# An expert block chosen, gathered and begun inside the last attention pair, with the routing of all other tokens beside it

### What is the reference?

```python
def _attn_ref(q, k, v, w1, b1, w2):
    ...                      # q, k, v: 4 batches, 8 heads, 576 positions, 64 wide
    scores = scores + bias.transpose(2, 0, 1)[None, :, :, :]
    ...
    return np.matmul(attn, v).astype(np.float32)

def _moe_ref(x, w_gate, w1, w2):            # x: 2304 tokens, 512 wide; 8 experts, 1024 wide
    logits = x @ w_gate
    expert_idx = np.argmax(logits, axis=1)
    ...
    gate_w = probs[np.arange(N), expert_idx]
    for e in range(E):
        ...
        h = np.maximum(xe @ w1[e], 0.0)
        ye = h @ w2[e]
        out[mask] = gate_w[mask, None] * ye

def _moe2_ref(x, w_gate, w_val, w_out, rms_g):   # 512 -> 1536 -> 512
    ...
    return (silu * val @ w_out).astype(np.float32)

def reference(**kwargs):
    ...
    x = np.ascontiguousarray(attn_out.transpose(0, 2, 1, 3)).reshape(B * S, H * D)
    x = _moe_ref(x=x, **moe_kwargs)
    return _moe2_ref(x=x, **moe2_kwargs)
```

### What was edited?

A new class `Choice` handles batch 0's first 512 tokens inside the last pair (pair 15): VectorE counts them per expert, picks the most frequent expert and orders up to 288 of its tokens; GpSimd gathers these rows, SyncE loads that expert's weights, and the transposes of the rows are put between pieces of the last pair's value matmuls. The first block's matmuls follow the last attention matmuls directly; `idle` and `fill` are gone. The routing of all other tokens is done between the steps of this block: its VectorE chain is cut at `low(0)` to `low(7)`, its matmuls stand between the `inner` and `outer` steps, and the tokens of the first block are moved out of the way (`away`). All later blocks move up one place; the chosen expert, if it has tokens left, is loaded a second time in its turn.

```diff
                             xp[64 * h:64 * h + 64, u, MIX, h, 0:64]).then_inc(s_st1[u], 16)
 
         def pair(p, u, uses):
+            if isinstance(p, int) and p == NPAIR - 1:
+                e.wait_ge(s_ql, sem.at(s_ql, NPAIR - 1))
+                e.wait_ge(s_kk, sem.at(s_kk, NPAIR - 1))
+                choice.first_weights(e)
+
             def next_bias(slots):
                 if not isinstance(p, int) and u == 1:
                     with e.If(uses % 2 == 1):
...
         each_pair(e, pair)
+        e.wait_ge(s_o, sem.at(s_o, NPAIR))
+        choice.later_weights(e)
         for p in (NPAIR - 2, NPAIR - 1):
             store_first(p, p % 2)
...
                 else:
                     add_logits(it * 2 - 2, 0)
-        e.wait_ge(s_ql, sem.at(s_ql, NPAIR - 1))
-        rt.constants(e)
-        for p in range(NPAIR - 3, NPAIR):
-            add_logits(p, p % 2)
+        e.wait_ge(s_pa, sem.at(s_pa, NPAIR - 3))
+        choice.sums(e)
+        choice.columns(e)
+        rows_stored = (NPAIR - 2) // 2
+        e.wait_ge(s_st0[0], sem.at(s_st0[0], 32 * rows_stored))
+        e.wait_ge(s_st1[0], sem.at(s_st1[0], 64 * rows_stored))
+        choice.gather(e, xd[0:S, :])
+        add_logits(NPAIR - 3, 1)
+        choice.first_lo(e, 0)
+        add_logits(NPAIR - 2, 0)
+        add_logits(NPAIR - 1, 1)
+        choice.later_lo(e)
 
...
                 if isinstance(p, int) and p == 0 and s == MIX:
                     e.wait_ge(s_wg, sem.at(s_wg, 32))
+                if isinstance(p, int) and p == NPAIR - 1 and s == 1:
+                    choice.totals_read(e)
                 if exists(np_):
                     scores(e, np_, nu, nuses, ns, 0)
                 if from_pair(p, 1):
                     values(p - 1, 1 - u, uses - 1 + u, VISITS[s])
+                if isinstance(p, int) and p == NPAIR - 1 and s == 0:
+                    e.wait_ge(s_b, sem.at(s_b, p * TPP + 3))
+                    choice.totals(e)
                 if exists(np_) and ns != MIX:
                     scores(e, np_, nu, nuses, ns, 1)
+                if isinstance(p, int) and p == NPAIR - 1 and s == MIX:
+                    e.wait_ge(s_b, sem.at(s_b, NPAIR * TPP))
+                    choice.places(e)
                 if s == MIX - 1:
                     past_second(e, p, u, lambda: turn_back(p - 2, ot, back_ps))
 
         each_pair(e, pair)
         last = NPAIR - 1
-        values(last, 1, NPAIR // 2 - 1, range(NK))
+        values(last, 1, NPAIR // 2 - 1, range(0, 8))
+        choice.invert(e)
+        values(last, 1, NPAIR // 2 - 1, range(8, 12))
+        e.wait_ge(s_xf, sem.at(s_xf, last - 1))
+        e.wait_ge(s_xs, sem.at(s_xs, last - 1))
+        choice.turn(e, 0)
+        values(last, 1, NPAIR // 2 - 1, range(12, 15))
+        choice.turn(e, 1)
+        values(last, 1, NPAIR // 2 - 1, range(15, NK))
         turn_back(last - 1, ot, back_low)
-        turn_back(last, ot_last, back_ps)
+        choice.turn(e, 2)
+        turn_back(last, ot_last, back_last)
 
...
+                choice.count(e)
+            for s in range(TILES):
                 np_, nu, nuses, ns = next_of(p, u, uses, s)
                 if exists(np_):
...
 
         for h in range(2):
             add_bias(0, 0, 0, 0, h)
         each_pair(e, pair)
+        choice.order(e)
+        choice.indices(e)
+        choice.second_parts(e)
+        choice.x_lo(e, 0)
+        choice.x_lo(e, 1)
         normal(NPAIR - 2, 0, NPAIR // 2 - 1, back_low)
         inverse(NPAIR - 1, 1)
-        normal(NPAIR - 1, 1, NPAIR // 2 - 1, back_ps)
+        choice.x_lo(e, 2)
+        normal(NPAIR - 1, 1, NPAIR // 2 - 1, back_last)
 
...
         for h in range(2):
             exps(0, 0, 0, 0, h)
         each_pair(e, pair)
+        choice.first_hi(e, 0)
+        choice.scale(e, 0)
+        choice.scale(e, 1)
+        choice.x_hi(e, 0)
+        choice.scale(e, 2)
+        choice.x_hi(e, 1)
         keep_out(NPAIR - 1, ot_last)
         normal(NPAIR - 2, 0, NPAIR // 2 - 1, back_low)
-        normal(NPAIR - 1, 1, NPAIR // 2 - 1, back_ps)
+        choice.x_hi(e, 2)
+        normal(NPAIR - 1, 1, NPAIR // 2 - 1, back_last)
 
...
-    def vector(self, e):
+    def vector(self, e, low, first_of_run):
...
         e.tensor_tensor(t0[:, :, :], lg[:, :, :], over_e(mx[:, :]), ALU.subtract).then_inc(self.s_t0, 1)
+        low(0)
...
         e.tensor_scalar(rt.lead[:, :], self.lead_f[:, :], -1.0, float(E), ALU.mult, ALU.add).then_inc(rt.s_lead, 1)
+        low(1)
...
+        tt(dpad[:, 0:CAND], dpad[:, 0:CAND], rt.away[:, :], ALU.add)
+        low(2)
...
         e.wait_ge(self.s_b, sem.at(self.s_b, 1))
+        low(3)
...
+        e.tensor_copy(rt.idx[:, NSUB:SLOTS], self.idx_ps).then_inc(rt.s_idx, 1)
+        low(4)
...
                                 g[:, t:t + NT // 2].unsqueeze(2).to_broadcast([P, NT // 2, NCOL]), ALU.mult).then_inc(self.s_g, 1)
+        low(5)
+        first_of_run()
...
         e.tensor_copy(rt.tabs[:, 96:128], tabf[:, 96:128]).then_inc(rt.s_tab, 1)
+        low(6)
+        low(7)
...
     def sync(self, e, early):
-        sem, ew = self.sem, self.ew
+        sem, ew, rt = self.sem, self.ew, self.rt
+        e.wait_ge(rt.s_lead, sem.at(rt.s_lead, 1))
+        lead = e.value_load(rt.lead[0:1, 0:1], min_val=0, max_val=E - 1)
+
+        def second(c):
+            e.dma_start(ew.raw_of(c), ew.source(c, lead)).then_inc(ew.s_raw[c], 16)
+        second(0)
+        e.wait_ge(self.s_h, sem.at(self.s_h, 4))
+        second(1)
+        second(2)
+        e.wait_ge(ew.s_w, sem.at(ew.s_w, 5))
+        second(3)
+        e.wait_ge(self.s_ixt, sem.at(self.s_ixt, 1))
+        e.dma_start(self.idxd.rearrange("(c p) a -> c (p a)", p=P), self.idxt[:, :]).then_inc(self.s_ixd, 16)
         used, runs = self.used(e), self.runs(e)
         self.all_tables(e)
...
+    def first_tensor(self, e, route, normed):
+
+        sem, ew = self.sem, self.ew
+        between = {2: route.counts}
+        e.wait_ge(self.s_xl, sem.at(self.s_xl, NSUB))
+        for f in range(KF):
+            if f in (0, 4):
+                ew.first_ready(e, f // 2)
+            self.inner(e, 0, 0, f, between.get(f))
+            if f == 0:
+                route.fold(e)
+            if f == 2:
+                normed(e)
+            if f in (2, 6):
+                ew.first_ready(e, f // 2)
+            if f >= 2:
+                self.outer(e, 0, f - 2)
+            if f == 5:
+                route.invert(e)
+        route.gates(e)
+        e.wait_ge(self.s_ixf, sem.at(self.s_ixf, 1))
+        e.transpose(self.banks.x[0][0:SLOTS, 384:384 + P], self.idxf[:, :], self.ident[:, :]).then_inc(self.s_ixp, 1)
+        self.outer(e, 0, 6)
+        e.wait_ge(self.s_ixt, sem.at(self.s_ixt, 1))
+        self.turn(e, 1, 0)
+        self.outer(e, 0, 7)
+        self.turn(e, 1, 1)
+        self.turn(e, 1, 2)
...
+    def first_scalar(self, e, route):
+
+        ew = self.ew
+        self.high(e, 0, 0)
+        route.tails(e)
+        ew.first_hi(e, 2)
+        self.high(e, 0, 1)
+        route.exponents(e)
+        self.high(e, 0, 2)
+        ew.first_hi(e, 3)
+        e.sem_inc(ew.s_hi, 4)
+        self.high(e, 0, 3)
+        self.high(e, 0, 4)
+        route.numbers(e)
+        self.high(e, 0, 5)
+        self.split_hi(e, 0, 0, 0)
+        self.high(e, 0, 6)
+        self.split_hi(e, 0, 0, 1)
+        self.high(e, 0, 7)
+        e.activation(self.warm[:, :], self.rt.eps[:, :], ACT.Sqrt)
+        for s in range(NSUB):
+            self.scale(e, 1, s, self.rt.s_gs)
+        for s in range(NSUB):
+            self.x_hi(e, 1, 1, s)
+        self.split_hi(e, 0, 0, 2)
...
+    def first_vector(self, e, route):
+
+        ew = self.ew
+
+        def second_lo(c):
+            e.wait_ge(ew.s_w, self.sem.at(ew.s_w, 4 + c))
+            ew.lo(e, 1, c, ew.raw_of(c))
+        route.vector(e, lambda f: self.low(e, 0, f), lambda: second_lo(0))
+        e.wait_ge(self.s_ixp, self.sem.at(self.s_ixp, 1))
+        e.tensor_copy(self.idxt[:, :], self.banks.x[0][0:SLOTS, 384:384 + P]).then_inc(self.s_ixt, 1)
+        for s in range(NSUB):
+            self.x_lo(e, 1, 1, s)
+        second_lo(1)
+        route.second_tables(e)
+        second_lo(2)
+        e.wait_ge(self.s_rg, self.sem.at(self.s_rg, 16 * KD))
+
...
+    def sums(self, e):
+        part = self.rt.part[:, 0, 0:CAND, :]
+        e.tensor_tensor(self.lg[:, :, :], part[:, :, 0:E], part[:, :, E:2 * E], ALU.add).then_inc(self.s_sum, 1)
+        e.wait_ge(self.s_sum, 1)
+        e.wait_ge(self.s_v, 1)
+        e.tensor_tensor(self.t0[:, :, :], self.lg[:, :, :], self.over(self.mx[:, :], E), ALU.subtract).then_inc(self.s_sum, 1)
+
+    def count(self, e):
+        lg, wq, oh = self.lg[:, :, :], self.wq[:, :, :], self.oh[:, :, :]
+        e.wait_ge(self.s_sum, 1)
+        self.do(e, e.tensor_reduce(self.mx[:, :], lg, AX.X, ALU.max))
+        self.do(e, e.tensor_tensor(wq, lg, self.over(self.mx[:, :], E), ALU.is_equal))
```

(216 more changed lines are left out.)

358 lines of the change are left out of this document (166 added, 192 removed).

### Where does the old version spend its time?

The page is one execution under the profiler, slowest core; times in us unless marked ns, Lnnn a source line. Parts: engine busy times, 40 slices in busy tenths (PEclk is TensorE's granted clock), DMA queues, the critical chain, the costliest instruction groups (busy, mean ns, idle before and its releaser), DMA issues.

```text
span 1016.5 us, 27755 instructions
## 1 busy us (share of the span) xinstructions
PE 983.2 (97%) x10129; PEld 856.9 (84%) x10130; DVE 773.8 (76%) x1197; ACT 419.4 (41%) x830; POOL 201.6 (20%) x192
## 2 busy tenths in 40 slices
PE   6888999999999999999999999999999999999997
PEld 2357888888888999999999999888888888888996
DVE  8998999999958378574664799786777787767674
ACT  7975666666636365353532433211221122112211
POOL 1035665555404112221210000010010001000101
PEclk9979999999999999999999999999999999999999
DMA  4883867677327656234221800030110001000100
GB/s 152 304 298 147 282 204 285 189 250 252 117 55 263 229 179 219 96 116 157 72 76 57 288 2 1 1 97 1 42 41 0 0 31 42 1 1 1 42 1 32
DMA packets 66560, 117.46 MB, mean 116 GB/s; under 512 B 27120, under 2 KB 36384, under 8 KB 64464
## 3 DMA queue, kind: packets, MB, share of 16 engines
q1 hardware_dynamic: 62480, 103.45, 30.0%
q0 software_dynamic: 4032, 13.37, 3.8%
HBM read 91.41 MB, written 25.40 MB: 115 GB/s over the span
## 4 chain that ended last, share of the span: by engine, by line
PE 88%; issue 1%; DVE 1%; ACT 1%; DMA 0%; POOL 0%; DVEq 0%; POOLq 0%; ACTq 0%
PE psum L1831 29%; PE psum L1839 14%; PE psum L1316 11%; PE psum L1325 11%; PE psum L593 9%; PE psum L465 9%; PE psum L607 2%; PE psum L1302 1%; PE psum L909 1%; DVE f_eg L1784 0%; ACT a_pr L701 0%; PE psum L1365 0%; DMA e_xin<-x_tokens,r_idx 0%; ACT a_ot L728 0%; PE psum L929 0%
## 5 line engine op out<-in xcount | busy, mean ns | idle before, releaser
L1784 DVE RECIPROCAL f_eg<-f_eg 128x512 f32<-128x512 f32 (+1 forms) x60 | 181.5, 3026 | 0.0
L1750 ACT ACTIVATE f_eg<-psum 128x512 f32<-128x512 f32 (+1 forms) x60 | 33.4, 556 | 317.0 <-PE psum L1831 317.0
L1831 PE MATMUL psum<-f_x,f_ghi 128*128 128x384 f32 (+2 forms) x480 | 138.1, 368 | 0.4 <-DVE f_x L1643 0.4
L1831 PE MATMUL psum<-f_x,f_vhi 128*128 128x384 f32 (+2 forms) x480 | 137.4, 367 | 0.0
L701 ACT ACTIVATE a_pr<-a_sc,a_nmax 128x576 f32<-128x576 f32 x144 | 110.9, 771 | 62.1 <-DVE a_nmax L640 61.8
L640 DVE CUSTOM_DVE_ANT_0 a_sc<-psum,a_bias 128x576 f32<-128x576 f32 x144 | 103.9, 743 | 13.9 <-issue 5.6
L1717 POOL DMA_INDIRECT out<-f_ob,f_cols x18 | 17.7, 985 | 458.2 <-ACT f_ob L1734 319.0
L465 PE MATMUL psum<-a_khi,a_qs 128*128 128x288 f32 x320 | 100.1, 333 | 5.1 <-DVE a_nmax L640 4.2
L593 PE MATMUL psum<-a_pt,a_v 32*64 32x128 f32 (+1 forms) x4608 | 100.3, 294 | 4.4 <-issue 3.0
L651 DVE STREAM_TRANSPOSE a_pt<-a_pr 128x576 f32<-128x576 f32 x144 | 104.1, 757 | 0.0
L1831 PEld LDWEIGHTS psum<-f_x,f_ghi 128*128 128x128 f32 x480 | 89.2, 188 | 13.6 <-DVE f_x L1643 0.6
(11 more groups left out here) (245 smaller groups left out, 2097.9 us busy)
## 6 DMA issues: line engine op xcount, KB each, us to landing
a_v<-v SPq DMA_DIRECT2D x16, 1152.0 KB, 5.6
e_raw<-ew SPq DMA_DIRECT2D x16, 1024.0 KB, 5.4
bias_ihj<-b_res SPq DMA_DIRECT2D x36, 288.0 KB, 2.8
a_bias<-bias_ihj SPq DMA_DIRECT2D x16, 576.0 KB, 6.5
a_qraw<-q SPq DMA_DIRECT2D x15, 576.0 KB, 4.4
a_kraw<-k SPq DMA_DIRECT2D x15, 576.0 KB, 5.4
xn_t<-e_yn SPq DMA_DIRECT2D x8, 576.0 KB, 3.1
x_tokens<-a_xp SPq DMA_DIRECT2D x64, 64.0 KB, 3.7
```

Source lines behind the costliest of these rows:

```text
L1750: e.activation(self.eg[:, k % 2, 0:w], self.g_ps[k % 2][:, 0:w], ACT.Exp, scale=-1.0).then_inc(self.s_e, 1)
L1784: e.reciprocal(x, x).then_inc(self.s_c, 1)
L1831: mm = e.matmul(acc[:, 0:width], a, b, start=(q == 0 and i == 0), stop=(q == KD - 1 and i == 2))
```

### How fast was the old version?

| | before |
|---|---|
| median of 3 runs, us | 1019.72 |
| span of the profiled execution, us | 1016.5 |
| TensorE busy, us (share of the span) | 983.2 (97%) |
| VectorE busy, us | 773.8 (76%) |
| ScalarE busy, us | 419.4 (41%) |
| GpSimd busy, us | 201.6 (20%) |
| mean granted TensorE clock, of full speed | 0.994 |
| matmuls nobody reads (`idle`, L909) on the chain that ended last | 1% |

### What did the forecast say?

TensorE was taken to bound the kernel, with a 26.6 us gap before the first block to win from. The terms 15 - 5 - 5 - 6 - 1 = -2 us gave 1021.7 us, range 1010 to 1030 us.

### What happened to the run time?

New time over old: 1.0116, so slower.

After the change the kernel takes 1030.51 us (median of 4 runs, 1029.11 to 1033.93) against 1019.14 us of the kernel before in the same series: ratio 1.0116, 95% interval 1.0098 to 1.0134. It became 11.4 us slower. The profiled execution took 1029.11 us, with a span of 1027.2 us.

What follows compares the result with a forecast made beforehand.

Steps and rivals of the forecast that it cites:

- The block starts earlier: Between attention and the expert blocks: the first block was to begin at about 304 us, 15 us earlier.
- The sort's matmuls move into the block: In the first block: matmuls inverting the sort, 2.5 us for indices and as much for gates, cost 5 us.
- Waits for VectorE's low parts in the first block: In the first block: VectorE places low parts among routing steps and TensorE waits, about 5 us in all.
- VectorE's queue behind the block: Before the second block's first low part: splits, table steps and result copy leave TensorE standing about 6 us.
- The sum: Over the whole change: 15 - 5 - 5 - 6 - 1 = -2 us, a slight loss.
- The strongest way to be faster: In the first block: VectorE's steps hide under its matmuls; with an earlier gather, some 8 us remain won.
- The 8 us to be won there: Gain if the gather lands about 3 us sooner and VectorE's steps hide under the block's matmuls: 1011.7 us.
- rows 3 us sooner: Ahead of the first block: the gathered rows land about 3 us sooner, one condition for ending faster.
- the 6 and 1 us behind the block: After the first block: TensorE stands about 6 us for VectorE's steps; 1 us goes to the next block's inputs.

### Why was the prediction wrong?

The forecast was 1021.7 us (1010 to 1030), near no change, with the largest chance, 0.43, on slower; 1030.51 us were measured, 11.4 us slower than the kernel before and just above the range. The main cause is VectorE: TensorE waited 11.2 us, in the first block and at the head of the second, for low parts of the hidden values that VectorE made too late, and not at all for them there in the kernel before.

1. **The block starts earlier: nearly right.** It was said to begin 15 us earlier, TensorE standing still for the gathered rows ahead of it. It began 13.4 us earlier (305.57 instead of 318.96 us), after a wait of 4.6 us for the rows.
2. **The sort's matmuls move into the block: right.** 5 us were counted; the two groups of 18 matmuls took 2.1 us each, with the small ones beside them some 4.6 us.
3. **Waits for VectorE's low parts in the first block: 5 us were counted, 10.3 were lost. This step failed.** The block grew from 27.1 to 43.4 us, by 16.3 us; without some 4.6 us of the sort's matmuls and 1.4 us for the next inputs, 10.3 us remain. Of these TensorE waited 6.4 us; the rest is, for the most part, matmuls that ran at a lower clock behind two of these waits (3.4 us), which the prediction put at nothing. It placed the routing steps and the low parts of the hidden values in one queue on VectorE, each at its old length, and left out that the change also has GpSimd subtract two weight chunks at that moment, 4.65 and 4.63 us. Beside these, VectorE's copy and scan of eight columns took 2.23 and 3.82 us instead of 0.17 us, and ended with GpSimd's instruction. The next low parts, and so TensorE, came later. With ScalarE writing these two chunks in GpSimd's place, with values that are not the low parts, both instructions took 0.17 us, TensorE waited 2.0 us for low parts in the block, the block took 37.4 us and the kernel 1024.36 us, 6.2 us less: the largest gain from one edit. So the queue by itself made shorter waits than the 5 us counted, and the steps that GpSimd held up made the difference.
4. **VectorE's queue behind the block: the right size.** 6 us were counted for the weight splits, the table steps and the copy of the result ahead of the second block's first low part. TensorE waited 4.8 us there, and the head of that block, up to the sum of squares of the first block, took 12.8 us instead of 6.4, part of it at a lower clock (0.87 over the head). With the tables and one split moved to where VectorE had been idle, the head took 8.4 us at full clock and the kernel 1027.45 us, 3.1 us less.
5. **The sum.** From the traces: 13.4 won, less 4.6, 10.3, 1.4, 6.4 and 1.0 in the rest of the second block, makes 10.3 us lost; the two spans differ by 10.7 us, the medians by 11.4. In the rest of the second block TensorE waited 0.6 us for a low part, and the chain of waits leads from there to a weight load of 8.1 us; no run tested this last 1.0 us.

So the main cause stands in two places: the block begun early is paced by VectorE, which does the routing of all other tokens beside it, and TensorE waits. GpSimd holding VectorE makes the larger part of the first place; the steps queued ahead of the second block's first low part make the second. With both edits, GpSimd's two chunks written by ScalarE and VectorE's tables and one split moved forward, the kernel took 1019.88 us, ratio to the kernel before 1.0006 (0.9990 to 1.0022), so the two make up the loss. What is won in front is then used up by the routing work and the shorter waits that are left (the block took 36.6 us, against 27.1, and the second's head 8.4 against 6.4).

The strongest way to be faster, VectorE's steps hidden under the block's matmuls, did not come about: in the stretch of the first block VectorE was busy for 30.55 us, against 13.99 us in the first block of the kernel before. The 8 us to be won there also depend on which waits are meant: by the prediction's own terms, rows 3 us sooner and the 5 us of waits inside the block gone make 6 us, and 8 us come out only if the 6 and 1 us behind the block go instead.

The Trainium skill, "SBUF — State Buffer", section "Who interferes with whom", says that a VectorE instruction with two SBUF inputs, or one in a two-port mode, which copies can enter, contends with GpSimd for a port pair that the two share, and that the later of the two waits until the other is done. Of reductions it says that they never contend on this chip. The trace agrees: the copy and the scan (two SBUF inputs) ended 0.03 us after GpSimd's instruction, and the reduction `r_lead_f` ran through at 0.16 us in the middle of it. Which mode the copy ran in no run shows.

The lower clock is part of both losses, and what it costs by itself was not settled. Behind a wait of 2.7 us, 24 matmuls took 4.97 us instead of 3.20, in a stretch with a granted clock of 0.66; behind a pause of 0.7 us, ahead of which stood the 18 narrow matmuls of the sort, 12 took 3.23 us instead of 1.60 at 0.52, about the lower level of 1.2 GHz. Behind the waits of 1.3 and 1.7 us before that the clock stayed at 1.00. Over the first block it was 0.92; with both edits, and shorter pauses, it was 1.00. Two runs filled TensorE's pauses with matmuls that nobody reads and left VectorE's and GpSimd's work as it was. The first filling was too long and took 1035.98 us; the second, shorter, took 1029.79 us with the clock still at 0.92, so neither shows what the lost clock is worth.

### What carries over to other kernels?

When a chain of small steps is moved from a gap to beside the main work, it is no longer free: whatever the main work needs from the same engine stands behind it, and each wait is paid by the engine that bounds the kernel. Count the queue of that engine in order, with the waits, and put steps nobody waits for into its idle times (here 2.6 and 2.3 us that were there). Look at what the other engines do at the same moment too: a long GpSimd instruction can hold one step of a chain of short VectorE steps for almost as long as it lasts (here by up to 4.3 us for one of some 4.6 us), and the pauses that this makes on TensorE can lower its clock on top.

### What did the runs show of the hardware?

A short VectorE instruction can be held until a GpSimd subtraction of 128x2048 beside it ends: a product that takes 0.16 us elsewhere took 4.49 us, a sum that takes 0.31 us took 4.64 us. Which one is hit differs from run to run. With GpSimd's second subtraction it was the scan in the change's own trace, the product `r_lead_q` with the short filling, and the sum `r_pre` with the long one. A few hundredths of a microsecond are enough: `r_lead_q` took 0.16 us where its record began 0.02 us after GpSimd's, and 4.49 us where it began 0.03 us after. VectorE instructions with an operand in PSUM, such as the low part of the hidden values at 315.59 us (0.45 us), ran at their usual length beside it. The GpSimd instruction itself was hardly lengthened in any run (4.50 to 4.67 us, against 4.52 to 4.54 us for the one ahead of the block, which held no VectorE instruction).
